# Interleaving the two heads on the partitions for queries and keys, and pooling values channel-major before TensorE turns them

**Profiler page.** The page is one execution under the profiler, slowest core; times in us unless marked ns, Lnnn a source line. Parts: engine busy times, 40 slices in busy tenths (PEclk is TensorE's granted clock), DMA queues, the critical chain, the costliest instruction groups (busy, mean ns, idle before and its releaser), DMA issues.

```text
span 1101.5 us, 15124 instructions
## 1 busy us (share of the span) xinstructions
PE 1062.8 (96%) x6347; PEld 822.2 (75%) x6347; DVE 500.5 (45%) x874; ACT 334.3 (30%) x742; POOL 143.6 (13%) x155
## 2 busy tenths in 40 slices
PE   7888788999999999999999999999999999999998
PEld 4656543678788878887888788878887888788887
DVE  7888731673444344433443344334433443344331
ACT  4666521521232223212321232223212321232210
POOL 5966311100020002000200020001000100011000
PEclk8998899899999999999999999999999999999999
DMA  9999599600201020102020202020201020000111
GB/s 210 258 262 293 197 405 427 238 1 0 77 16 61 1 77 7 70 1 77 1 77 1 77 1 77 1 76 1 77 1 62 15 77 1 1 0 31 47 48 48
DMA packets 16499, 93.50 MB, mean 85 GB/s; under 512 B 2352, under 2 KB 2736, under 8 KB 12336
## 3 DMA queue, kind: packets, MB, share of 16 engines
q1 hardware_dynamic: 15568, 79.96, 21.3%
q10 hardware_dynamic: 864, 12.58, 3.4%
HBM read 87.82 MB, written 4.72 MB: 84 GB/s over the span
## 4 chain that ended last, share of the span: by engine, by line
PE 86%; DVE 7%; DMA 4%; ACT 2%; SPq 1%; issue 1%; POOL 0%; DVEq 0%; POOLq 0%
PE banks L1287 24%; PE banks L1289 24%; PE banks L1288 24%; PE banks L1249 6%; DMA ring<-in_wts 2%; PE banks L1231 1%; DMA qk<-in_k 1%; DVE plT L745 1%; DVE xT L756 1%; PE banks L1120 1%; PE banks L1166 1%; ACT pd L559 1%; PE banks L1186 1%; DVE stat L719 1%; PE banks L1066 1%
## 5 line engine op out<-in xcount | busy, mean ns | idle before, releaser
L1287 PE MATMUL banks<-w_hi,h_hi 128*128 128x512 f32 x1152 | 457.0, 397 | 0.0
L1289 PE MATMUL banks<-w_hi,h_lo 128*128 128x512 f32 x1152 | 452.2, 393 | 0.0
L1288 PE MATMUL banks<-w_lo,h_hi 128*128 128x512 f32 x1152 | 449.9, 391 | 0.0
L932 DVE SCALAR_TENSOR_TENSOR h_lo<-banks,h_hi 128x512 fp32r<-128x512 f32 (+1 forms) x320 | 203.9, 638 | 472.6 <-ACT h_hi L673 472.5
L673 ACT ACTIVATE h_hi<-banks 128x512 fp32r<-128x512 f32 (+1 forms) x320 | 177.7, 556 | 607.9 <-PE banks L1249 607.9
L1287 PEld LDWEIGHTS banks<-w_hi,h_hi 128*128 128x128 f32 x1152 | 216.9, 188 | 57.7 <-issue 11.7
L1289 PEld LDWEIGHTS banks<-w_hi,h_lo 128*128 128x128 f32 x1152 | 216.5, 188 | 51.4
L1288 PEld LDWEIGHTS banks<-w_lo,h_hi 128*128 128x128 f32 x1152 | 217.0, 188 | 46.7
L511 POOL TENSOR_TENSOR w_lo<-ring,w_hi 128x512 fp32r<-128x512 f32 x32 | 49.6, 1567 | 767.6 <-ACT w_hi L666 767.2
L1249 PE MATMUL banks<-cT,tst 128*128 128x512 f32 (+1 forms) x320 | 121.3, 381 | 0.7 <-DVE h_lo L932 0.6
L956 DVE SCALAR_TENSOR_TENSOR acc<-banks,prob,acc 128x512 f32<-128x512 f32 x126 | 93.6, 743 | 18.2 <-PE banks L1289 18.2
(11 more groups left out here) (149 smaller groups left out, 561.7 us busy)
## 6 DMA issues: line engine op xcount, KB each, us to landing
ring<-in_wts SPq DMA_DIRECT2D x16, 2048.0 KB, 7.7
ring4b<-in_wts SPq DMA_DIRECT2D x6, 2048.0 KB, 17.2
ring4a<-in_wts ACTq DMA_DIRECT2D x4, 2048.0 KB, 13.6
ring4a<-in_wts SPq DMA_DIRECT2D x4, 2048.0 KB, 12.1
vwin<-in_vwin SPq DMA_DIRECT2D x16, 384.0 KB, 9.6
qk<-in_q SPq DMA_DIRECT2D x16, 288.0 KB, 7.5
qk<-in_k SPq DMA_DIRECT2D x32, 144.0 KB, 8.5
vraw<-in_vpool SPq DMA_DIRECT2D x16, 288.0 KB
```

The lines of the kernel that those rows point to most:

```text
L932: e.scalar_tensor_tensor(out=h_lo[:, g % 2, f, 0:w], in0=z_bank(g, f)[:, 0:w], scalar=0.0, in1=h_hi[:, g % 2, f, 0:w], op0=ALU.max, op1=AL ...
L1287: e.matmul(b[:, :], h_hi[:, g % 2, f, tile], w2_hi[:, f, :], start=(f == 0), stop=False)
L1288: e.matmul(b[:, :], h_hi[:, g % 2, f, tile], w2_lo[:, f, :], start=False, stop=False)
L1289: got = e.matmul(b[:, :], h_lo[:, g % 2, f, tile], w2_hi[:, f, :], start=False, stop=(f == FT - 1))
```

**Timings so far.**

| | us |
|---|---|
| time, median of 3 runs | 1106.38 (1105.64 to 1106.4) |
| the profiled execution: time, span | 1103.26, 1101.5 |
| TensorE matmuls busy | 1062.8 (96%) |
| VectorE busy | 500.5 (45%) |
| ScalarE busy | 334.3 (30%) |
| GpSimd busy | 143.6 (13%) |
| granted TensorE clock, mean | 0.978 |

**Reference program.**

```python
def attn(q, k, v):                     # 4 batches, 8 heads, 576 positions, 64 channels
    # pooled attention: means of 4 neighbouring positions, full softmax, result repeated 4 times
    q_d, k_d, v_d = (a.reshape(B, H, 144, 4, 64).mean(axis=3) for a in (q, k, v))
    out_up = np.repeat(softmax(scale * q_d @ k_d.T) @ v_d, 4, axis=2)
    # local attention: only keys closer than 4 positions
    s = np.where(abs(pos[:, None] - pos[None, :]) < 4, scale * q @ k.T, -1e9)
    return out_up + softmax(s) @ v
x = attn(q, k, v)                      # as 2304 x 512
logits = x @ phi                       # soft mixture of 8 experts with 4 slots each
slot_out = experts(softmax(logits, 0).T @ x)
x = softmax(logits, 1) @ slot_out
P = sinkhorn(exp(x @ w_gate), 8)       # second layer: every expert on every row
out = sum(P[:, e:e + 1] * (relu(x @ w1[e]) @ w2[e]) for e in range(8))
```

**Change tried.** Queries, keys and values of a pair now lie in one tile of four rows per partition: values (channel-major, the two heads one after the other on the partitions), queries (the heads on alternate partitions), and two key rows, of which each holds one head's keys on every second partition and zeros on the others. The first three pairs load the whole tile, zeros and all, with one transfer each; from the fourth pair on, values and queries come in one transfer and each head's keys in one to every second partition, so that the zeros stay. GpSimd pools the whole tile with two additions of 1152 and 576 elements in each partition, in place of four for queries and keys and two for values. The pooled scores take two products over all 128 partitions with 288 columns, in place of four over 64 partitions with 144. The pooled values are turned by TensorE with two transposes into one of the three shared banks, and ScalarE copies them to SBUF. VectorE no longer sets the zeros. Each pair holds the shared banks once more than before.

```diff
--- before.py
+++ after.py
@@ -37,7 +37,8 @@
 NG = E * NCH
 assert FT * D == UNIT and sum(n for _, n in CHUNKS) == TT
 
-NQK, NVW, NVR, NQP, NVP, NSM, NPL, NPT, WARM = 3, 3, 3, 2, 3, 3, 2, 2, 4
+NIN, NVW, NQP, NVP, NSM, NPL, NPT, WARM = 3, 3, 2, 3, 3, 2, 2, 4
+VALUE, QUERY, KEY = 0, 1, 2
 V_LAG, MIX_LAG = 2, 3
 FILL_FIRST, FILL_EARLY = 10, 6
 ROUNDS = PAIRS + MIX_LAG
@@ -95,6 +96,8 @@
             agenda[i + MIX_LAG, half] = ("x", i, half)
     places, takers = {}, []
     for r in range(ROUNDS):
+        if r < PAIRS:
+            takers.append(("value", r))
         if 0 <= r - V_LAG < PAIRS:
             takers.extend([("pooled", r - V_LAG, hd) for hd in range(2)])
         for n in range(PLACES):
...
@@ -155,7 +158,8 @@
     phi = sb(whole, "phi", [P, KT, SLOTS])
     gate = sb(whole, "gate", [P, KT, E])
     first = ExitStack()
-    qk2 = sb(first, "qk2", [P, 2, 3, KAT])
+    in_a = sb(first, "in_a", [P, 1, 4, KAT])
+    v_pool = sb(first, "v_pool", [SPH, NVP, 2, P])
     first.close()
 
     cT = sb(whole, "cT", [P, N], F32R)
...
@@ -185,20 +189,17 @@
     mask = sb(attn, "mask", [P, NB * BK])
     mask_b = sb(attn, "mask_b", [P, NB * BK], BF16)
     ident_b = sb(attn, "ident_b", [P, P], BF16)
-    qk1 = sb(attn, "qk1", [P, 1, 3, KAT])
+    in_b = sb(attn, "in_b", [P, 2, 4, KAT])
     vwin = sb(attn, "vwin", [P, NVW, NB, P])
-    vraw = sb(attn, "vraw", [SPH, NVR, POOL, 2, P])
-    qk_half = sb(attn, "qk_half", [P, 2, SP, 2])
-    v_half = sb(attn, "v_half", [SPH, 2, 2, P])
-    qk_pool = sb(attn, "qk_pool", [P, NQP, 2, SP])
-    v_pool = sb(attn, "v_pool", [SPH, NVP, 2, P])
+    half = sb(attn, "half", [P, 4, SP, 2])
+    pooled = sb(attn, "pooled", [P, NQP, 4, SP])
     pl = sb(attn, "pl", [P, NPL, 2 * NB, BK])
     pd = sb(attn, "pd", [SPH, NSM, 4, SP])
     stat = sb(attn, "stat", [P, NSM, 3, 2 * NB + 4])
     plT = sb(attn, "plT", [P, NPT, 2 * NB, QUADS, BK])
     pdT = sb(attn, "pdT", [SPH, 2, 2, SP])
     attn.close()
-    qk = [qk2[:, 0, :, :], qk2[:, 1, :, :], qk1[:, 0, :, :]]
+    spans = [in_a[:, 0, :, :], in_b[:, 0, :, :], in_b[:, 1, :, :]]
     local_stat, pooled_stat = stat[:, :, :, 0:2 * NB], stat[0:SPH, :, :, 2 * NB:]
 
     mid = ExitStack()
@@ -249,14 +250,15 @@
     const_in = mark("const", ["sel", "phi", "gate"], 16)
     ident_in = mark("ident", ["ident"], 16)
     mask_in = mark("mask", ["mask"], 16)
-    qk_in = [mark(f"qk{n}", [(i, a) for i in range(n, PAIRS, NQK) for a in range(3)], 16) for n in range(NQK)]
+    spans_in = [mark(f"spans{n}", [(n, "all")] + [(i, a) for i in range(n + NIN, PAIRS, NIN)
+                                                  for a in ("value_query", "key0", "key1")], 16) for n in range(NIN)]
     vwin_in = [mark(f"vwin{n}", range(n, PAIRS, NVW), 16) for n in range(NVW)]
-    vraw_in = [mark(f"vraw{n}", range(n, PAIRS, NVR), 16) for n in range(NVR)]
     unit_in = [mark(f"weights{n}", [u for u in range(2 * SOFT) if UNIT_SLOT[u] == n], 16) for n in range(len(slots))]
     stored = mark("out", range(TT), 16)
 
     scored = mark("scored", range(PAIRS))
     pscored = mark("pscored", range(PAIRS))
+    v_turned = mark("values_turned", range(PAIRS))
     turned = mark("turned", [(i, hd) for i in range(PAIRS) for hd in range(2)])
     pv_done = mark("values", range(PAIRS))
     x_turned = mark("x_turned", cuts)
...
@@ -281,17 +282,16 @@
     lexp = mark("local_exp", range(PAIRS))
     pdT_copied = mark("pooled_copied", [(i, hd) for i in range(PAIRS) for hd in range(2)])
     up_made = mark("up", range(PAIRS))
+    v_copied = mark("pooled_values", range(PAIRS))
     x_copied = mark("x_copied", cuts)
     part_copied = mark("part_copied", parts)
     d_act = mark("dispatch_act", [(b0, kind) for b0 in range(B) for kind in ("alpha", "exp") if b0 or kind == "exp"])
 
     stat_set = mark("stat_set", ["set"])
-    qk_halved = mark("qk_halved", [(i, a) for i in range(PAIRS) for a in range(3)])
-    qk_pooled = mark("qk_pooled", range(PAIRS))
+    halved = mark("halved", range(PAIRS))
+    pooled_made = mark("pooled", range(PAIRS))
     dprob = mark("pooled_prob", range(PAIRS))
     lprob = mark("local_prob", range(PAIRS))
-    v_halved = mark("v_halved", range(PAIRS))
-    v_pooled = mark("v_pooled", range(PAIRS))
 
     hid_zero = mark("hidden_zero", ["zero"])
     sin_pe = mark("slot_input_pe", ["sum"])
...
@@ -355,7 +358,7 @@
 
     def bank_given_back(job):
         kind, *of = job
-        return {"pooled": lambda: (pdT_copied, tuple(of)),
+        return {"pooled": lambda: (pdT_copied, tuple(of)), "value": lambda: (v_copied, of[0]),
                 "x": lambda: (x_copied, tuple(of)), "part": lambda: (part_copied, tuple(of)),
                 "total": lambda: (logit_copied, of[0]), "max": lambda: (d_dve, (of[0], "new")),
                 "spread": lambda: (d_dve, (of[0], "weights")), "slots": lambda: (d_dve, (of[0], "slots")),
@@ -384,21 +387,16 @@
     def sync(e):
         on = Once(e)
 
-        def load_qk(i):
-            n = i % NQK
-            if i >= NQK:
-                on.wait_ge(scored, i - NQK)
-                on.wait_ge(pscored, i - NQK)
-                on.wait_ge(qk_pooled, i - NQK)
-            e.dma_start(qk[n][:, 0, 0:S], q_d[i, :, :]).then_inc(qk_in[n].sem, 16)
+        def load_spans(i):
+            n = i % NIN
+            if i < NIN:
+                e.dma_start(spans[n], first_d[i, :, :, :]).then_inc(spans_in[n].sem, 16)
+                return
+            on.wait_ge(scored, i - NIN)
+            on.wait_ge(halved, i - NIN)
+            e.dma_start(spans[n][:, VALUE:QUERY + 1, :], vq_d[i, :, :, :]).then_inc(spans_in[n].sem, 16)
             for hd in range(2):
-                rr = slice(DH * hd, DH * (hd + 1))
-                e.dma_start(qk[n][rr, 1 + hd, EDGE:EDGE + S], k_d[i, rr, :]).then_inc(qk_in[n].sem, 16)
-
-        def load_vraw(i):
-            if i >= NVR:
-                on.wait_ge(v_pooled, i - NVR)
-            e.dma_start(vraw[:, i % NVR, :, :, :], vpool_d[i, :, :, :, :]).then_inc(vraw_in[i % NVR].sem, 16)
+                e.dma_start(spans[n][hd::2, KEY + hd, EDGE:EDGE + S], k_d[i, hd, :, :]).then_inc(spans_in[n].sem, 16)
 
         def load_vwin(i):
             m = i % NVW
@@ -406,22 +404,19 @@
                 on.wait_ge(pv_done, i - NVW)
             e.dma_start(vwin[:, m, :, :], vwin_d[i, :, :, :]).then_inc(vwin_in[m].sem, 16)
 
-        load_qk(0)
+        load_spans(0)
         e.dma_start(ident[:], ident_d).then_inc(ident_in.sem, 16)
         e.dma_start(mask[:, :], mask_d).then_inc(mask_in.sem, 16)
-        load_qk(1)
-        load_vraw(0)
+        load_spans(1)
         load_vwin(0)
-        load_qk(2)
+        load_spans(2)
         for i in range(1, 3):
-            load_vraw(i)
             load_vwin(i)
         for dst, src in ((sel, sel_d), (phi, phi_d), (gate, gate_d)):
             e.dma_start(dst[:], src).then_inc(const_in.sem, 16)
         for r in range(PAIRS):
             if r + 3 < PAIRS:
-                load_qk(r + 3)
-                load_vraw(r + 3)
+                load_spans(r + 3)
             if 3 <= r + 1 < PAIRS:
                 load_vwin(r + 1)
         on.wait_ge(pv_done, PAIRS - 1)
@@ -448,35 +443,19 @@
     def gpsimd(e):
         on = Once(e)
 
-        def pool_qk(i):
-            n = i % NQK
-            on.wait_ge(qk_in[n], (i, 2))
+        def pool_spans(i):
+            n = i % NIN
+            on.wait_ge(*spans_of(i))
             if i:
-                on.wait_ge(qk_pooled, i - 1)
-            halves = [(qk[n][:, 0, 0:S], slice(0, P), 0)]
-            halves += [(qk[n][DH * hd:DH * (hd + 1), 1 + hd, EDGE:EDGE + S], slice(DH * hd, DH * (hd + 1)), 1)
-                       for hd in range(2)]
-            for a, (src, rr, which) in enumerate(halves):
-                src = src.rearrange("p (g j) -> p g j", j=POOL)
-                e.tensor_tensor(qk_half[rr, which, :, :], src[:, :, 0:2], src[:, :, 2:4],
-                                ALU.add).then_inc(qk_halved.sem, 1)
-                on.wait_ge(qk_halved, (i, a))
+                on.wait_ge(pooled_made, i - 1)
+            src = spans[n][:, :, EDGE:EDGE + S].rearrange("p a (g j) -> p a g j", j=POOL)
+            e.tensor_tensor(half[:, :, :, :], src[:, :, :, 0:2], src[:, :, :, 2:4], ALU.add).then_inc(halved.sem, 1)
+            on.wait_ge(halved, i)
             if i >= NQP:
                 on.wait_ge(pscored, i - NQP)
-            e.tensor_tensor(qk_pool[:, i % NQP, :, :], qk_half[:, :, :, 0], qk_half[:, :, :, 1],
-                            ALU.add).then_inc(qk_pooled.sem, 1)
-
-        def pool_v(i):
-            on.wait_ge(vraw_in[i % NVR], i)
-            if i:
-                on.wait_ge(v_pooled, i - 1)
-            e.tensor_tensor(v_half[:, :, :, :], vraw[:, i % NVR, 0:2, :, :], vraw[:, i % NVR, 2:4, :, :],
-                            ALU.add).then_inc(v_halved.sem, 1)
-            on.wait_ge(v_halved, i)
-            if i >= NVP:
-                on.wait_ge(pv_done, i - NVP)
```

(84 more changed lines are left out.)

**Forecast.** The prediction took VectorE to bound ordinary attention rounds (busy 28.11 of 30 us). About -0.5 us at the start and +1.5 us in slot-sum rounds summed to about +1 us, 1107.4; it predicted 1107.2 us, range 1103.5 to 1111.5.

**Effect.** The kernel now needs 0.6% less time.

The change made the kernel faster: 1100.06 us (1096.09 to 1103.78, 9 runs) against 1105.64 us (1101.52 to 1108.35, 9 runs). The ratio is 0.994, with a 95% interval of 0.9919 to 0.996, that is 4.4 to 9.0 us. The profiled execution after has a span of 1098.2 us.

A forecast was written before the change was run, and what follows sets the result against it.

The forecast's parts named there:

- Time won in attention passes to the end one for one: End of attention: remaining weight loads start only after the last pair's values, so time won or lost reaches the end fully.
- The first rows of 9.4 KB move faster, and the start gains 0.5 us: Start: rows load at an estimated 370 GB/s, pair 3 lands about 1 us earlier, later pooling eats that; about -0.5 us.
- the added bytes at 1.2 MB: Start: the change was said to move about 1.2 MB more up to the keys of pair 3.
- The price of pooling: GpSimd's two wide additions: about 2.7 and 1.3 us, 4.0 together; queries and keys pooled 1.1 us later, hidden in steady rounds.
- No term for the loads in the steady rounds: Steady rounds: VectorE bounds ordinary ones, pooling is hidden a round ahead; only engine work was priced, no size for loads.
- TensorE's and ScalarE's added work shows in the rounds with slot sums, +1.5 us: About five slot-sum rounds: added work of about 0.4 us (TensorE) and 0.37 us (ScalarE) per round partly shows, +1.5 us.

**Why the prediction was wrong.**

The prediction was 1107.2 us, slightly slower; the kernel takes 1100.06 us, a ratio of 0.994 (0.9919 to 0.996).

**The main cause.** The change takes slow loads off DMA engines that were busy nearly all through attention. Before, keys went to 64 neighbouring partitions and the values for pooling to 72; after, keys go to every second partition and the values come with the queries to all 128. With about the same bytes for each pair, the DMA engines were busy 0.96, 0.98 and 0.91 of the time in the windows from 30, 60 and 90 us before, and 0.73, 0.85 and 0.68 after. The old kernel with its first three loads as whole tiles was no faster than the old kernel (ratio 1.0003, 0.9981 to 1.0026). Spreading nothing but the keys in it cut the time of a packet from 150 to 131 ns and took the ratio to 0.9946 (0.9927 to 0.9966), with all work of the engines as before. Leaving out nothing but the later loads of the values, and their bytes with them, took it to 0.9964 (0.9941 to 0.9987). Putting the keys back on neighbouring partitions in the new kernel cost engine time but no run time (0.9942, 0.9921 to 0.9962). So each of the two relieves the DMA engines enough, and the gain is not the sum of both. For the keys it is shown that the place alone does it; for the values the place was never changed alone.

The Trainium skill, SBUF — State Buffer, section "Door 1: The DMA port swizzle", has a reason: partitions 0 to 63 reach only 8 of the 16 ports through which DMA writes, at 196 GB/s measured for 1 MiB. By its formula every second partition reaches all 16. The traces agree in direction: 203 GB/s with the engines full while keys and values of the old layout were loaded among other loads, and 367 to 410 GB/s for loads to all 128 partitions. The Trainium skill, DMA: Bandwidth & Descriptors, section "Why a DMA increments its semaphore by 16 and not by 1", gives the number of engines as the largest up to 16 that divides the size of the slowest dimension, which for 72 partitions would be 12. No run here separates that from the ports.

**Time won in attention passes to the end one for one.** Right in kind: the last attention sum came 1.9 us sooner in the profiled execution, the end 3.3 us, and the wait for the weights stands between them both before and after. Behind attention TensorE's clock fell before (a mean of 0.62 from 141 to 144 us) and not after (1.00 from 140 to 150 us), which goes with the rest.

**The first rows of 9.4 KB move faster, and the start gains 0.5 us.** This step failed in its reason and in its size. It priced a load by the length of its pieces. With the same first loads cut into pieces of 2.3 KB they still moved at 367 to 408 GB/s, and pair 3 was 0.9 us later; with whole tiles put into the old kernel pair 3 was 2.2 us later, as the slow loads behind them stayed. The new kernel was 2.5 us behind at pair 2, level at pair 3 and 1.4 us ahead at pair 4: it had no wait for the keys of pair 3, where GpSimd had sat idle 5.29 us. It also put the added bytes at 1.2 MB, where three tiles of 1.20 MB in place of loads of 0.88 MB make 0.95 MB. The price of pooling was too high as well: the two additions took 2.17 and 1.15 us, 3.3 in place of 4.0.

**No term for the loads in the steady rounds.** This was the omission that mattered: behind the start the sum has only work of the engines. The DMA share of 0.96 stood in the rows that the prediction quoted, beside a rate of 264 GB/s, while weights moved at 421 GB/s with the same engines. The prediction used the full share at the start only. In the steady rounds the full queues went with waits in odd places: TensorE stopped for 1.15 us ahead of the first slot sums in the old kernel, for 3.77 and 3.34 us in an execution of the old kernel with more work for TensorE, and for 1.81 us in one with whole first tiles, each time waiting for nothing that the profile names. In five profiles with a relieved DMA queue TensorE's matmuls had no such wait at all: the new kernel, its variants with less TensorE work, with smaller pieces and with keys on neighbouring partitions, and the old kernel without value loads. The old kernel with spread keys had none above 0.5 us. The waits are for instructions, which TensorE also gets by DMA: all ten of them, in four executions, end 1.3 to 1.6 us after a 16 KB packet of one and the same instruction queue has landed, which is therefore taken for TensorE's. The packet ahead of the wait of 3.77 us began only 1.0 us after TensorE had stopped. Such a packet took 1.27 us on average in the old kernel and 0.98 us in the new one.

**TensorE's and ScalarE's added work shows in the rounds with slot sums, +1.5 us.** Wrong. The work is there, and larger than said (TensorE about 0.7 us a round in place of 0.4, ScalarE's copy 0.38 us), but these rounds got shorter: 7.28 us in place of 9.55, and 7.89 in place of 9.00. The added products fall where TensorE waited for ScalarE's softmax. There it even helped at one place: an idle stretch of 2.02 us shrank to 1.09, and the slot sums behind it ran at clock 1.00 in place of 0.5. With the work taken out of the new kernel, the stretch was 1.98 us again, the clock fell, and this round took 9.71 us. Yet that kernel took 1098.39 us, a ratio of 0.9952 (0.9929 to 0.9976) that can't be told from the new kernel's, and as much added work in the old kernel won nothing (1.0016, 0.9992 to 1.0039). The mean granted clock over all executions of a kernel says the same: it is 0.976 in the old kernel and 0.986 in the new one, but 0.983 in the old kernel with more work for TensorE, which gained nothing, and only 0.980 in the old kernel with spread keys, which gained as much as the new one. A higher clock is thus not what the gain rests on, though a part of the new kernel's gain may come by way of it.

**What stays open.** That TensorE's waits for issue are waits for instructions is read from when they end; that a full DMA queue makes the instructions late is argued from the waits that went when the share fell, as no run moved the instruction queue alone. The Trainium skill, Runtime: NRT & Kernel Launch, section "Instruction fetch mechanics", says that each sequencer fetches its instructions by DMA in blocks of 16 KiB; the traces agree, with packets of 16 KB on a queue of their own. How the 5.6 us divide between the start, these waits and the clock can't be read from one execution each.

**What to carry to other kernels.**

Read the DMA share beside the rate: a share near 1 at 264 GB/s, where other loads of the same kernel reach 421, says that some loads cost too much engine time, and the chain of waits need not name them. Look then for loads whose destination is one half of the partitions or a part such as 72 of them, and spread them over all 128 or every second one; one remedy may be enough. And when the DMA engines are full, the cost can turn up as short waits of other engines, so compare several executions before a wait in one trace is taken for a cause.

**What the runs showed of the hardware.**

- With loads of 144 KB to 64 neighbouring partitions and of 288 KB to 72 in the queue, among others, the DMA engines were full at 203 GB/s; loads to 128 partitions with pieces of the same 2.3 KB reached 367 to 408 GB/s. Loading the same keys to every second partition brought the mean packet from 150 to 131 ns.
- TensorE's waits for issue of over 0.5 us between 30 and 120 us, of up to 3.77 us, came only in kernels whose DMA share was 0.95 or more in one of the 30 us windows. Each ended 1.3 to 1.6 us after a 16 KB packet of one instruction queue had landed.
- GpSimd added 1152 elements on 128 partitions in 2.17 us and 576 in 1.15 us, 1.9 to 2.0 ns for an element, while 288 elements took 0.67 us and 512 on 72 partitions 1.27 us: one wide addition is cheaper than several narrow ones.
- With the same work of the engines, the stretch from the last pair's maximum to the last attention sum took 21.2 us in one execution and 18.0 in another (the new kernel, and the one with its keys on neighbouring partitions), and TensorE's clock stayed at one half for about 14 us in the first and 7 in the second.
